# First layer of the MoE chain as pairs of tiles by quarters of its width, with Strassen's seven products

**Profiler page.** How to read it: one execution, slowest core, us unless ns; L and a number is a source line. 1 busy time by engine, 2 the same in 40 slices (tenths; PEclk the granted TensorE clock), 3 DMA queues, 4 the chain that set the end, 5 groups by cost and what they waited for, 6 DMA issues and landing times.

```text
span 2010.8 us, 31139 instructions
## 1 busy us (share of the span) xinstructions
PE 1974.8 (98%) x11335; PEld 1819.5 (90%) x11335; DVE 1095.8 (54%) x1751; ACT 765.3 (38%) x1439; POOL 560.2 (28%) x748
## 2 busy tenths in 40 slices
PE   7899999999899999999999999999999999999999
PEld 6799999999888899988999889999888998899988
DVE  5742344346775565555665555655456555565553
ACT  5621232234533344433444333443334433344432
POOL 5400000001333333333333333333323333333330
PEclk9999999999999999999999999999999999999999
DMA  9610010113221222212532112222152221222211
GB/s 200 150 43 1 1 53 22 56 55 131 74 72 56 63 73 73 73 56 67 190 99 74 59 56 73 73 73 68 58 193 84 74 73 52 64 72 72 73 62 42
DMA packets 96757, 150.97 MB, mean 75 GB/s; under 512 B 32432, under 2 KB 52400, under 8 KB 96688
## 3 DMA queue, kind: packets, MB, share of 16 engines
q1 hardware_dynamic: 76144, 94.54, 15.7%
q0 software_dynamic: 18944, 55.07, 8.6%
q10 hardware_dynamic: 1600, 0.39, 0.1%
HBM read 134.23 MB, written 15.73 MB: 75 GB/s over the span
## 4 chain that ended last, share of the span: by engine, by line
PE 93%; DVE 3%; ACT 2%; DMA 1%; issue 1%; POOL 0%; ACTq 0%; POOLq 0%; DVEq 0%
PE ps L1577 13%; PE ps L1575 13%; PE ps L1573 13%; PE ps L1512 11%; PE ps L1514 11%; PE ps L1513 11%; PE ps L1369 7%; PE ps L1370 6%; PE ps L1371 6%; PE ps L1363 1%; DMA up_raw<-in_moe_w 1%; ACT acc L539 1%; PE ps L1329 0%; PE ps L1350 0%; PE ps L1332 0%
## 5 line engine op out<-in xcount | busy, mean ns | idle before, releaser
L1577 PE MATMUL ps<-dn_hi,h_lo 128*128 128x512 f32 x1152 | 449.5, 390 | 0.0
L1575 PE MATMUL ps<-dn_lo,h_hi 128*128 128x512 f32 x1152 | 449.4, 390 | 0.0
L1573 PE MATMUL ps<-dn_hi,h_hi 128*128 128x512 f32 x1152 | 448.6, 389 | 0.0
L487 POOL DMA_DIRECT2D up_raw<-in_moe_w x288 | 208.6, 728 | 681.2 <-DVE up_lo L1005 236.2
L1512 PE MATMUL ps<-X_hi,up_hi 128*128 128x384 f32 x768 | 258.7, 337 | 4.4 <-ACT sum_a L688 2.6
L1514 PE MATMUL ps<-X_hi,up_lo 128*128 128x384 f32 x768 | 257.8, 336 | 0.0
L1513 PE MATMUL ps<-X_lo,up_hi 128*128 128x384 f32 x768 | 257.5, 335 | 0.0
L1577 PEld LDWEIGHTS ps<-dn_hi,h_lo 128*128 128x128 f32 x1152 | 216.2, 188 | 45.1
L1575 PEld LDWEIGHTS ps<-dn_lo,h_hi 128*128 128x128 f32 x1152 | 216.2, 188 | 43.1
L1573 PEld LDWEIGHTS ps<-dn_hi,h_hi 128*128 128x128 f32 x1152 | 216.3, 188 | 43.0
L1079 DVE SCALAR_TENSOR_TENSOR acc<-ps,P,acc 128x512 f32<-128x512 f32 x126 | 94.5, 750 | 274.9 <-PE ps L1577 274.9
(11 more groups left out here) (154 smaller groups left out, 3504.1 us busy)
## 6 DMA issues: line engine op xcount, KB each, us to landing
dn_raw<-in_moe_w SPq DMA_DIRECT2D x192, 256.0 KB, 2.6
up_raw<-in_moe_w POOLq DMA_DIRECT2D x96, 256.0 KB, 3.1
up_raw<-in_moe_w POOLq DMA_DIRECT2D x192, 128.0 KB, 2.9
xs<-X_hi SPq DMA_DIRECT2D x28, 192.0 KB, 2.2
xs<-X_lo SPq DMA_DIRECT2D x28, 192.0 KB, 2.4
v_at<-in_v POOLq DMA_DIRECT2D x32, 144.0 KB, 4.5
X_hi<-xs SPq DMA_DIRECT2D x6, 768.0 KB, 4.1
X_lo<-xs SPq DMA_DIRECT2D x6, 768.0 KB, 5.7
```

The costliest lines, as they stand in the source:

```text
L487: pool.dma_start(up_raw[:, at * 256:at * 256 + width].rearrange("p (k f) -> p k f", f=128), w1_v[ds(e, 1), :, kt, f * 128:(f + 1) * 128].r ...
L1573: nc.tensor.matmul(dst, hh[:, f, cols], dn_hi[:, f, :], start=f == 0, stop=False, skip_group_check=True)
L1575: nc.tensor.matmul(dst, hh[:, f, cols], dn_lo[:, f, :], start=False, stop=False, skip_group_check=True)
L1577: last = nc.tensor.matmul(dst, hl[:, f, cols], dn_hi[:, f, :], start=False, stop=f == KF - 1, skip_group_check=True)
```

**Starting point.**

| what | value |
|---|---|
| time, median of 3 runs | 2014.24 us (2010.62 to 2014.49) |
| profiled execution: own time, span | 2012.51 us, 2010.8 us |
| TensorE matmul (PE) busy | 1974.8 us, 98% |
| VectorE (DVE) busy | 1095.8 us, 54% |
| ScalarE (ACT) busy | 765.3 us, 38% |
| GpSimd (POOL) busy | 560.2 us, 28% |
| chain that ended last, share on PE | 93% |
| mean granted TensorE clock | 0.997 |

**Computes.**

```python
x = attn(q, k, v)              # (4, 8, 576, 64), softmax in chunks of 64 -> x: (2304, 512)
h = x @ w_in                   # first layer: (2304, 512) @ (512, 2048)
x = (h - np.tanh(h)) @ w_out   # (2304, 2048) @ (2048, 512)
logits = x @ w_gate            # second layer's router, 8 experts
logits = logits - logits.max()
P = np.exp(logits)
for _ in range(8):
    P /= P.sum(1, keepdims=True) + 1e-09
    P /= P.sum(0, keepdims=True) + 1e-09
    P *= N / E
for e in range(8):
    out += P[:, e:e + 1] * (np.maximum(x @ w1[e], 0) @ w2[e])   # w1[e]: (512, 1024), w2[e]: (1024, 512)
```

**Change tried.** The first layer now goes by pairs of tiles (768 tokens) and quarters of its width (512). One such turn is two "quads" of the seven products, with tanh and the split of the four resulting blocks behind each, then the down product of eight output blocks. There are 12 turns; the weights of a quarter are loaded, mixed and split anew for each pair. The operand sets of the next pair (X1, X2), and of the second layer's pairs 0 and 1 (Y0, Y1), are made beside turns 0, 1, 4, 5, 8, 9, 10 and 11; that of pair 2 (Y2) beside the first expert. Attention now keeps its output unsplit in the accumulators, and pair 0's operands are made from it during attention. Logits are fp32 matmuls of the unsplit sums with 8 columns of `w_gate`. In the second layer the order of pairs becomes 0, 1, 2, and the low parts of the weights no longer lie in parts of X.

```diff
-    HALVES = w_in.shape[1] // F
...
+    QUADS1 = 2
+    KF1 = 2 * QUADS1
+    F1 = KF1 * 128
+    PARTS = w_in.shape[1] // F1
+    TURNS1 = PAIRS * PARTS
+    DN_ORDER1 = [f for n in range(QUADS1) for f in (n, n + QUADS1)]
+    LAST1 = TURNS1 - 1
+    Q0 = QUADS1 * TURNS1
...
+        set_a = sb("set_a", [128, 2 * SETS], fp32r)
...
+        set_b = sb("set_b", [128, 2 * SETS], fp32r)
+        up_hi = sb("up_hi", [128, 2, 7 * 256], fp32r)
+        up_lo = sb("up_lo", [128, 2, 7 * 256], fp32r)
...
+        kept = sb("kept", [128, 4, TOK], fp32)
...
+        ring = nc.alloc_sbuf_tensor_at("ring", [128, 4, 2, WIDE], fp32r, offset=acc01_at)
...
+        X1, X2, Y0, Y1, Y2 = range(5)
+        PAIR_OF = (1, 2, 0, 1, 2)
+        SET_ORDER = (B11, B21, T1, B22, T2, T3, T4)
...
+        SET_AT = {0: (X1, 0), 1: (X1, 1), 4: (X2, 0), 5: (X2, 1), 8: (Y0, 0), 9: (Y0, 1), 10: (Y1, 0), 11: (Y1, 1)}
...
+            def load_up(u, n, of, quads):
+                pool.wait_ge(up_ready, 2 * u)
+                for f, at, kt in ((n, 1, slice(0, KD)), (n + quads, 0, slice(2, 4)), (n + quads, 3, slice(0, 2))):
+                    width = (kt.stop - kt.start) * 128
+                    pool.dma_start(up_raw[:, at * 256:at * 256 + width].rearrange("p (k f) -> p k f", f=128),
+                                   of(kt, f)).then_inc(up_loaded, 16)
...
+            def set_low(g, x):
+                dve.wait_ge(set_hi, 7 * g + x + 1)
+                nc.vector.tensor_tensor(by_kt(set_dst(g, x, 1)), set_src(g, x), f32(by_kt(set_dst(g, x, 0))),
+                                        ALU.subtract).then_inc(set_lo, 1)
...
+            def set_t1(g):
+                first, second = (two_of(PAIR_OF[g], 0, half) for half in range(2))
+                if g >= Y0:
+                    dve.wait_ge(gate_ready, PAIR_OF[g] + 1)
+                dve.wait_ge(set_lo, made(g, B11))
+                nc.vector.tensor_tensor(first, second, first, ALU.subtract).then_inc(set_add, 1)
...
+            def gate11(i, n):
+                dve.wait_ge(tanh_a, use_a(i, n, C11) + 1)
+                dve.wait_ge(c11_made, quad1(i, n) + 1)
+                nc.vector.tensor_tensor(kept11, kept11, tmp_a, ALU.subtract).then_inc(gated_a, 1)
...
+            def rest11(i, n):
+                dve.wait_ge(hi11, quad1(i, n) + 1)
+                nc.vector.tensor_tensor(hid(1, n, C11), kept11, f32(hid(0, n, C11)), ALU.subtract).then_inc(lo11, 1)
...
+            def y(i, half, m):
+                pair, g = i // PARTS, KD * (1 - half) + m
+                into, d = half_of(pair, m, half), bank(D_BANK[g % 3], TOK)
+                dve.wait_ge(down_done, downs1(i, g) + 1)
+                if i % PARTS == 0:
+                    nc.vector.tensor_copy(into, d).then_inc(acc_done, 1)
                 else:
-                    hi, lo, src = dn_hi[:, j - KF, :], dn_lo[:, j - KF, :], raw[:, j % RING, :]
-                nc.vector.tensor_tensor(lo, src, f32(hi), ALU.subtract).then_inc(w_ready, 1)
...
+            def first_quad1(i):
+                u = quad1(i, 0)
+                make11(u)
+                dn_chunk_lo1(i, 0)
+                gate11(i, 0)
+                dn_chunk_lo1(i, 1)
+                rest11(i, 0)
+                make12(u)
+            def second_quad1(i):
+                u = quad1(i, 1)
+                gate12(i, 0)
+                make11(u)
+                rest12(i, 0)
+                make22(u - 1, 0)
+                gate11(i, 1)
+                gate22(i, 0)
+                rest11(i, 1)
+                rest22(i, 0)
+                dn_chunk_lo1(i, 2)
+                gate21(i, 0)
+                make12(u)
+                rest21(i, 0)
+            def down1(i):
+                make22(quad1(i, 1), 1)
+                gate12(i, 1)
+                gate22(i, 1)
+                rest12(i, 1)
+                rest22(i, 1)
+                dn_chunk_lo1(i, 3)
+                gate21(i, 1)
+                rest21(i, 1)
+                u0, u1 = quad1(i + 1, 0), quad1(i + 1, 1)
+                g, second = SET_AT.get(i, (None, None))
+                up_plain_lo(u0, 0)
+                for m in range(3):
+                    y(i, 1, m)
+                up_mixed_lo(u0, 0)
+                y(i, 1, 3)
+                if i == PARTS + 1:
+                    copy_gate(0)
+                elif i == 2 * PARTS + 1:
+                    copy_gate(1)
+                if second == 0:
+                    set_low(g, 0)
+                    set_low(g, 1)
+                    set_t1(g)
+                elif second == 1:
+                    set_t2(g)
+                    set_t3(g)
+                    set_t4(g)
+                y(i, 0, 0)
+                up_plain_lo(u1, 1)
+                y(i, 0, 1)
+                if second == 0:
+                    set_low(g, 2)
+                    set_low(g, 3)
+                elif second == 1:
+                    set_low(g, 4)
+                    set_low(g, 5)
+                up_mixed_lo(u1, 1)
+                y(i, 0, 2)
+                y(i, 0, 3)
+                if second == 1:
+                    set_low(g, 6)
...
-                            last = nc.tensor.matmul(bank(6 + half, TOK)[0:2 * E, :], wg[:, j + 2 * row, :],
-                                                    stage(X, region, row)[:, cols],
-                                                    start=j == 0 and row == 0 and X is X_hi,
-                                                    stop=j == 1 and row == 1 and X is X_lo)
...
-                    for n in range(SUB * half, SUB * (half + 1)):
-                        last = nc.tensor.matmul(gate_ps[:, n * E:(n + 1) * E], LOGIT_SB[pair][:, n * 128:(n + 1) * 128],
-                                                stack_id[:, :], start=True, stop=True)
...
+            def down1(X, i):
+                u = quad1(i, 1)
+                down_part1(i, 0, 0)
+                p7(X, u, 1)
+                down_part1(i, 1, 0)
+                p4(X, u, 1)
+                down_part1(i, 2, 0)
+                for g in range(3):
+                    down_part1(i, g, 1)
+                for g in range(3, 2 * KD):
+                    for n in range(QUADS1):
+                        down_part1(i, g, n)
...
+            def logits(pair):
+                pe.wait_ge(gate_loaded, 16)
+                pe.wait_ge(acc_done, downs1((pair + 1) * PARTS, 0))
+                wait(pe, gate_copied, pair)
+                last = None
+                for t in range(2 * SUB):
                     for kt in range(KD):
+                        last = nc.tensor.matmul(gate_ps(pair)[:, t * E:(t + 1) * E],
+                                                acc_of(pair)[:, kt, t * 128:(t + 1) * 128], wg[:, kt, :],
+                                                start=kt == 0, stop=kt == KD - 1)
+                last.then_inc(gate_ready, 1)
...
+            pe.wait_ge(x0_lo, x0_at(B11, 1) + 1)
+            p1(set_a, 0, 0)
             attend(STEPS - 3)
-            up(0, 0, fresh=True, groups=[1])
+            pe.wait_ge(shifted, STEPS)
+            pe.wait_ge(x0_lo, x0_at(T1, 1) + 1)
+            p5(set_a, 0, 0)
             turn(STEPS + 2)
-            up(0, 0, fresh=True, groups=[2])
+            pe.wait_ge(x0_lo, x0_at(B21, 1) + 1)
+            p2(set_a, 0, 0)
             attend(STEPS - 2)
-            up(0, 0, fresh=True, groups=[3])
+            pe.wait_ge(x0_lo, x0_at(T2, 1) + 1)
+            p6(set_a, 0, 0)
             attend(STEPS - 1)
-            up(0, 0, fresh=True, groups=range(4, AHEAD))
...
+            p3(set_a, 0, 0)
+            pe.wait_ge(x0_lo, len(X0_ORDER))
+            second_quad1(set_a, 0)
+            down1(set_a, 0)
+            for i in range(1, TURNS1):
+                X = set_b if i // PARTS == 1 else set_a
+                if i % PARTS == 0:
+                    pe.wait_ge(set_lo, 7 * (i // PARTS))
+                quad(X, quad1(i, 0), 0)
+                if i in (PARTS + 1, 2 * PARTS + 1):
+                    logits(i // PARTS - 1)
+                second_quad1(X, i)
+                down1(X, i)
+            pe.wait_ge(set_lo, 7 * (Y0 + 1))
+            quad(set_b, quad2(0, 0), 0)
+            logits(2)
+            quad(set_b, quad2(0, 1), 1, after_p6=turn_max)
+            quad(set_b, quad2(0, 2), 2, after_p6=spread_max)
+            quad(set_b, quad2(0, 3), 3)
+            first_down()
...
-            last_logits(1, range(2))
-            pe.wait_ge(gated, LAST_UP)
-            pe.wait_ge(up_ready, LO_OPS[0])
-            strassen(Z_BANK[0], 0, B11, A11, first=True).then_inc(p1_done, 1)
-            pe.wait_ge(acc_done, LAST_DOWN - 2)
-            strassen(Q_BANK, 0, B21, A12, first=True).then_inc(p2_done, 1)
-            pe.wait_ge(pair_lo, 4)
-            pe.wait_ge(acc_done, LAST_DOWN - 1)
-            p5(0, 0)
-            p1(0, 1)
-            pe.wait_ge(pair_lo, 7)
-            p6(0, 0)
```

(166 more changed lines are left out.)

1609 lines of the change are left out of this document (735 added, 874 removed).

**After the run.** Slower: a run takes 5.0% more time than it did.

The changed kernel takes 2114.44 us (median of 4 runs, 2106.00 to 2116.39), the kernel before 2013.41 us in the runs of the same chips: a ratio of 1.0495, 95% interval 1.0479 to 1.0512, slower by about 101 us. The profiled execution's span is 2114.7 us against 2010.8 us.

The account below looks back on a forecast made before the run. The prediction took the kernel to be bound by TensorE, if VectorE can keep up. Its terms summed as 2014.2 - 24.9 - 7 + 6 + 8 + 5 = 2001.3 us, range 1984 to 2017.

Parts of the forecast that it names:

- One product in eight of the up projection removed: First layer: 1,152 matmuls become 1,008, so 144 fewer at 0.173 us each, saving 24.9 us.
- VectorE's load as the thing that decides: Eight of twelve first-layer turns load VectorE to some 29 of 31 us; 1 us stall each, 8 us added.
- The clock: In the slower case only: the lowered TensorE clock adds 3 us.
- The seam between the layers: Between the layers: pair 0's operands are now ready, so 7 us of idle time and lowered clock come back.
- Logits: 72 fp32 calls, two records each at 0.12 to 0.15 us, take 17 to 21 us, against 12.6: 6 us more.
- The start and the first expert: Pair 0's set made in a row at the start, and a set besides the router in the first expert: 5 us added.
- The way to the other side: VectorE, full in set turns, holds TensorE 4 us in each; with the clock about 2028 us; chance of slower 0.14.

**Why the prediction was wrong.**

The main cause of the measured outcome: the first layer's weights, which the change prepares anew in each of 12 turns through one raw buffer, come too late in each turn. ScalarE works in order and waits for them, so its copies of the next turn's first products are late, TensorE idles about 3 us a turn, and its clock falls to half for a while in nine of the eleven turns that were cut out of the trace (two of the nine carry logits, which bring a drop of their own). With the same work, and only the place of these operations in ScalarE's and VectorE's programs changed, the kernel took 2077.6 us in place of 2114.4, and the eleven turns 392.2 us in place of 426.0. That is 36.8 of the 101 us, more than any other edit gave. The rest is the first expert, the logits at half clock and the start, below.

- One product in eight of the up projection removed, 24.9 us. Right in count (a twelfth of the first layer, one turn, has 180 matmuls and had 192), and not seen in the time. A turn would last 31.1 us of matmuls against 33.3 us for the same share of the layer before. Without logits it lasted 34.4 to 38.5 us, and 33.5 to 35.8 us with the earlier weights, when two short waits in the down product still ate the gain.
- VectorE's load as the thing that decides, 1 us of stall in each of the eight turns in which another pair's operand set is made. This is the step that failed. The load was counted well (24 us, or 29 with a set; measured 21.7 to 29.4 in turns of 34.4 us and more), but the turns without a set stalled too, 34.4 to 37.1 us, and with the work on two sets cut to 32 of 384 columns four turns were only 10.3 us shorter together. What the sum left out is the length of a chain: copy, remainder, transfer, sums, copy, remainder, once for each of two quads over one buffer, begun after the last hidden block. In one turn it took from 199.0 to 217.0 us, while TensorE started the last matmul of its down product at 211.7 us. The diff shows the order: a load of weights waits for the remainders of the quad before it, and VectorE's program puts the weights' remainders behind the last hidden block.
- The clock. The prediction put 3 us on it in its worst case only. The granted clock was 0.93 in the eleven turns, by estimate worth 30 us, and 0.78 in the first expert, where it is part of the 17.8 us by which TensorE's busy time grew. Short waits had a price again in half-speed matmuls behind them: in one turn waits of 1.03 and 1.90 us were followed by 3.2 us at half speed.
- The seam between the layers, 7 us back. It was lost instead: the first expert went from 77.9 to 118.0 us. Pair 0's operands were ready, as forecast, but ScalarE waited for stores of pair 1's blocks out of a small ring before it copied the first product (13.25 us of idle TensorE). With pair 2's first blocks moved behind the first quad the first expert took 108.1 us, and the kernel 2106.0 us. The rest of this stretch is the logits and the router's sums, for which TensorE waits 9.8 us; the longest of these waits, 6.90 us, ends behind a weight remainder in VectorE's program. Of these only the logits were taken apart by a run.
- Logits, 6 us more. Each of the 72 calls is two records of the trace, 48 for a pair. The price of a record was right at full clock (0.12 us) and the count was right, but they ran at half clock: three blocks of 9.6 to 10.2 us, 30 us in place of 17 to 21. Leaving 18 of 24 calls of each block out gave 24.3 us.
- The start and the first expert, 5 us together. The start alone cost 11.8 us. With pair 0's operands made on 32 of 384 columns it was 6.6 us shorter; what the other 5 us are stays open.
- The way to the other side (VectorE full in the set turns, 2028 us) had the sign of the outcome, but named another mechanism, and put it at 14 us above the time before, where 101 were measured.

With the earlier weights, the later blocks of pair 2 and a quarter of the logits in one kernel, 64 of the 101 us were gone (2050.0 us), and the eleven turns were back at 376.9 us, where they had been (376.4). That kernel leaves three quarters of the logits out, so not all of the 64 us can be had with the full work.

**What to carry to other kernels.**

Busy shares do not show whether a chain fits. Where operands are prepared anew for each step through one buffer, add up the whole chain (load, mix, split, remainder, as many rounds as share the buffer) from where its first part may start in program order, and compare it with what TensorE has left of the step; here 18 us of chain, two rounds, stood against 13 us of down product that were left. In an in-order engine put the short copies that TensorE waits for ahead of anything that waits for a transfer, and reckon each wait that remains at more than its length, as the clock may fall behind it.

**What the runs showed of the hardware.**

A block of small matmuls brought the clock down, also where TensorE was busy all the time. Around the first pair's logits, 24 fp32 calls of 128x128 weights with 8 columns, the clock of the changed kernel was as follows; here TensorE had also idled 2.8 of the 6 us ahead of the block. The columns are length of the stretch in us, busy time of PE, PEld, DVE, ACT and POOL, clock, DMA share and GB/s.

```profile
286.00:292.00 6.00, 3.21 (x17) 2.57 (x16) 4.75 (x8) 4.28 (x8) 2.30 (x4) 1.00 0.25 75
292.00:302.00 10.00, 10.00 (x50) 10.00 (x50) 1.29 (x3) 0.52 (x1) 1.44 (x2) 0.52 0.18 61
302.00:306.00 4.00, 4.00 (x13) 4.00 (x13) 0.05 (x1) 0.90 (x2) 0.00 (x0) 0.50 0.00 0
306.00:312.00 6.00, 6.00 (x36) 6.00 (x36) 5.13 (x10) 3.95 (x9) 0.00 (x0) 0.99 0.01 3
```

It fell at the block and stayed at half (1.2 GHz of 2.4) for 4 us beyond it. With the next turn's first weights split earlier, TensorE had no wait ahead of the block, which began at 278.94 us at full clock, and the clock fell in mid-block: 1.00 up to 281 us, 0.81 from there to 284, 0.50 from 284 to 288. At half clock the 384-column matmuls start 0.32 us apart (those of the first expert's first products, at 581.13 and 581.45 us), at full clock 0.173 us. The Trainium skill, "TensorE: Matmul & The Clock Gate", section "Wait — 56ns, not 53.3ns?", gives N / 1.2 GHz between the starts of N columns at the low level, by which 384 columns take an estimated 320 ns, and the trace agrees. At the high level it gives N / 2.4 GHz and 2.5 ns, an estimated 162.5 ns; the trace has 173 ns, and the measurement decides.
